# Attention and two MLPs on one core: reciprocal and quotient of the second MLP kept in the PSUM bank of its input product

**Profiler page.** One profiled execution on the slowest core, in us unless ns is written; L12 is line 12 of the kernel. 1 busy time (PEld: TensorE's weight loads), 2 busy tenths in 40 slices (PEclk: granted clock), 3 DMA queues, 4 the chain that ended last, 5 costly groups with the idle time before them and its releaser, 6 DMA issues.

```text
span 652.5 us, 9963 instructions
## 1 busy us (share of the span) xinstructions
PE 619.4 (95%) x3504; PEld 586.2 (90%) x3504; DVE 487.2 (75%) x1056; ACT 345.9 (53%) x838; POOL 208.5 (32%) x217
## 2 busy tenths in 40 slices
PE   5777899999999999999999997899999999999997
PEld 4767899999999999999999996899999999999995
DVE  3877767555666556555555589999999999999995
ACT  4686544343343353342333275666765576567654
POOL 4545984000000000000122356455443334444431
PEclk9898989999999999999999999999999999999999
DMA  8879920221022201200344410000100010001001
GB/s 183 191 186 244 260 59 14 60 60 41 21 60 48 48 17 33 48 1 4 94 130 130 129 33 1 1 2 0 49 1 1 2 49 0 2 1 49 1 1 49
DMA packets 82211, 37.56 MB, mean 58 GB/s; under 512 B 59761, under 2 KB 76145, under 8 KB 81777
## 3 DMA queue, kind: packets, MB, share of 16 engines
q1 hardware_dynamic: 82160, 36.92, 22.2%
HBM read 32.58 MB, written 3.15 MB: 55 GB/s over the span
## 4 chain that ended last, share of the span: by engine, by line
PE 82%; DVE 11%; ACT 2%; issue 1%; ACTq 0%; DVEq 0%
PE acc L852 12%; PE acc L854 12%; PE acc L853 12%; PE hid L852 9%; PE hid L854 9%; PE hid L853 9%; PE att L852 3%; PE att L854 3%; PE att L853 3%; PE att L841 3%; DVE probs L677 2%; PE att L820 2%; PE att L788 1%; PE att L827 1%; DVE poly L767 1%; DVE g_lo L739 1%
## 5 line engine op out<-in xcount | busy, mean ns | idle before, releaser
L852 PE MATMUL hid<-x_hi,w_in_hi 128*128 128x384 f32 x384 | 130.5, 340 | 0.6 <-DVE x_lo L684 0.6
L854 PE MATMUL hid<-x_hi,w_in_lo 128*128 128x384 f32 x384 | 129.6, 338 | 0.0
L853 PE MATMUL hid<-x_lo,w_in_hi 128*128 128x384 f32 x384 | 129.4, 337 | 0.0
L428 POOL TENSOR_TENSOR w_out_lo<-w_out_raw,w_out_hi 128x512 fp32r<-128x512 f32 x32 | 42.8, 1337 | 246.8 <-ACT w_out_hi L456 246.8
L446 POOL TENSOR_SCALAR qpart<-habs,ab 128x384 f32<-128x384 f32 x64 | 52.3, 817 | 137.8 <-ACT poly L601 136.6
L852 PE MATMUL acc<-g_hi,w_out_hi 128*128 128x384 f32 x256 | 90.9, 355 | 0.0
L853 PE MATMUL acc<-g_lo,w_out_hi 128*128 128x384 f32 x256 | 87.0, 340 | 0.0
L854 PE MATMUL acc<-g_hi,w_out_lo 128*128 128x384 f32 x256 | 87.0, 340 | 0.0
L700 DVE TENSOR_TENSOR g_lo<-g_full,g_hi 128x384 fp32r<-128x384 f32 x64 | 41.2, 644 | 55.3 <-ACT g_hi L456 55.1
L852 PE MATMUL acc<-w_out_hi,g_hi 128*128 128x512 f32 x192 | 76.1, 396 | 5.7 <-DVE g_lo L739 5.7
L854 PE MATMUL acc<-w_out_hi,g_lo 128*128 128x512 f32 x192 | 76.1, 396 | 0.0
(11 more groups left out here) (119 smaller groups left out, 1262.0 us busy)
## 6 DMA issues: line engine op xcount, KB each, us to landing
w_in_raw<-in_moe_w_in_dram SPq DMA_DIRECT2D x32, 256.0 KB, 4.1
w_out_raw<-in_moe_w_out_dram SPq DMA_DIRECT2D x16, 512.0 KB, 4.1
vw<-in_v_dram SPq DMA_DIRECT2D x32, 120.0 KB, 2.6
q_raw<-in_q_dram SPq DMA_DIRECT2D x32, 96.0 KB, 2.6
vs_raw<-in_v_dram SPq DMA_DIRECT2D x4, 768.0 KB, 7.4
out_dram<-out_sb SPq DMA_DIRECT2D x12, 256.0 KB, 2.0
k_raw<-in_k_dram SPq DMA_DIRECT2D x16, 104.0 KB
k_raw<-in_k_dram SPq DMA_DIRECT2D x16, 100.0 KB
```

The source lines that it names most:

```text
L428: pool.tensor_tensor(w_out_lo[:, f, :], w_out_raw[:, f, :], w_out_hi[f][:, :].bitcast(F32), ALU.subtract).then_inc(pool_w_out, 1)
L852: pe.matmul(dst, lhs[0], rhs[0], start=start, stop=False)
L853: pe.matmul(dst, lhs[0], rhs[1], start=False, stop=False)
L854: return pe.matmul(dst, lhs[1], rhs[0], start=False, stop=stop)
```

**Old kernel.**

- time, median of 3 runs (lowest to highest): 654.24 us (653.11 to 656.0)
- the profiled execution, span from first to last instruction: 652.5 us
- PE (TensorE matmul) busy: 619.4 us, 95%
- DVE (VectorE) busy: 487.2 us, 75%
- ACT (ScalarE) busy: 345.9 us, 53%
- POOL (GpSimd) busy: 208.5 us, 32%
- granted TensorE clock, mean: 0.992
- chain that ended last: PE 82%, DVE 11%, ACT 2%

**Task.**

```python
def _moe2_ref(x, w_in, w_out, a, b):
    h = x @ w_in
    h2 = h * h
    h3 = h2 * h
    P = a[0] + a[1] * h + a[2] * h2 + a[3] * h3
    Q = 1.0 + np.abs(b[0]) * np.abs(h) + np.abs(b[1]) * h2
    g = P / (Q + 1e-06)
    return (g @ w_out).astype(np.float32)
```

**Patch.**

`recip` is renamed `logq` and holds only the logarithm. The exponential writes 1/Q into the PSUM bank that held h, once P has been made (`dve_c2`). VectorE's Newton correction writes there, and so does the product with P. Both halves of g are then taken from the bank. The bank comes free for the next hidden product after the low half of g (`dve_g2`), no longer after P. The buffer `poly` comes free after the product (`dve_gf`), no longer after the low half.

```diff
--- before.py
+++ after.py
@@ -139,7 +139,7 @@
     poly = place("poly", [P, R3, CH])
     habs = place("habs", [P, 2, CH])
     qpart = place("qpart", [P, 2, CH])
-    recip = place("recip", [P, 2, CH])
+    logq = place("logq", [P, 2, CH])
     newton = place("newton", [P, 2, CH])
     g2_hi = place("g2_hi", [P, R2, CH], F32R)
     g2_lo = place("g2_lo", [P, R2, CH], F32R)
@@ -588,14 +588,14 @@
                 act.wait_ge(dve_gf, e + 1)
                 if e >= R2:
                     act.wait_ge(pe_o2, e - R2 + 1)
-                copy(g2_hi[:, e % R2, :], poly[:, e % R3, :]).then_inc(act_g2, 1)
+                copy(g2_hi[:, e % R2, :], hid2[e % 4][:, 0:CH]).then_inc(act_g2, 1)
 
             for i in range(STEPS + 2):
                 n, f = i // FT, i % FT
                 if i < STEPS:
                     act.wait_ge(pe_h2, i + 1)
                     if i >= R3:
-                        act.wait_ge(dve_g2, i - R3 + 1)
+                        act.wait_ge(dve_gf, i - R3 + 1)
                     hb = hid2[i % 4][:, 0:CH]
                     act.activation(habs[:, i % 2, :], hb, ACT.Abs)
                     act.activation(poly[:, i % R3, :], hb, ACT.Identity, scale=ab[:, 3:4], bias=ab[:, 2:3]).then_inc(act_b, 1)
@@ -607,9 +607,10 @@
 
                     e = i - 1
                     act.wait_ge(pool_q, e + 1)
-                    act.activation(recip[:, e % 2, :], qpart[:, e % 2, :], ACT.Ln, bias=one_eps[:, 0:1]).then_inc(act_ln, 1)
+                    act.activation(logq[:, e % 2, :], qpart[:, e % 2, :], ACT.Ln, bias=one_eps[:, 0:1]).then_inc(act_ln, 1)
                     act.wait_ge(act_ln, e + 1)
-                    act.activation(recip[:, e % 2, :], recip[:, e % 2, :], ACT.Exp, scale=-1.0).then_inc(act_recip, 1)
+                    act.wait_ge(dve_c2, e + 1)
+                    act.activation(hid2[e % 4][:, 0:CH], logq[:, e % 2, :], ACT.Exp, scale=-1.0).then_inc(act_recip, 1)
                 if i >= STEPS:
                     high(i - 2)
                 if 3 <= i < 3 + LW:
@@ -736,7 +737,7 @@
 
             def g2_low(e):
                 dve.wait_ge(act_g2, e + 1)
-                dve.tensor_tensor(g2_lo[:, e % R2, :], poly[:, e % R3, :], g2_hi[:, e % R2, :].bitcast(F32),
+                dve.tensor_tensor(g2_lo[:, e % R2, :], hid2[e % 4][:, 0:CH], g2_hi[:, e % R2, :].bitcast(F32),
                                   ALU.subtract).then_inc(dve_g2, 1)
 
             for i in range(STEPS + 2):
@@ -757,14 +758,14 @@
 
                     e = i - 1
                     dve.wait_ge(act_recip, e + 1)
-                    nw, rc = newton[:, e % 2, :], recip[:, e % 2, :]
+                    nw, rc = newton[:, e % 2, :], hid2[e % 4][:, 0:CH]
                     dve.scalar_tensor_tensor(out=nw, in0=qpart[:, e % 2, :], scalar=one_eps[:, 0:1], in1=rc,
                                              op0=ALU.add, op1=ALU.mult).then_inc(dve_t, 1)
                     dve.wait_ge(dve_t, e + 1)
-                    dve.scalar_tensor_tensor(out=nw, in0=nw, scalar=2.0, in1=rc, op0=ALU.subtract, op1=ALU.mult,
+                    dve.scalar_tensor_tensor(out=rc, in0=nw, scalar=2.0, in1=rc, op0=ALU.subtract, op1=ALU.mult,
                                              reverse0=True).then_inc(dve_u, 1)
                     dve.wait_ge(dve_u, e + 1)
-                    dve.scalar_tensor_tensor(out=poly[:, e % R3, :], in0=poly[:, e % R3, :], scalar=ab[:, 0:1], in1=nw,
+                    dve.scalar_tensor_tensor(out=rc, in0=poly[:, e % R3, :], scalar=ab[:, 0:1], in1=rc,
                                              op0=ALU.add, op1=ALU.mult).then_inc(dve_gf, 1)
                 if 3 <= i < 3 + LW:
                     split_w_in(FT - LW + i - 3)
@@ -907,7 +908,7 @@
                 elif i < 4:
                     pe.wait_ge(dve_h, STEPS - 4 + i + 1)
                 else:
-                    pe.wait_ge(dve_c2, i - 3)
+                    pe.wait_ge(dve_g2, i - 3)
                 hidden(hid2[i % 4], f, n % 2, pe_h2)
 
             def output2(i):
```

**Estimate beforehand.** TensorE was taken to bound the second MLP's steady stretch, VectorE its fill and tail. Gains of 3.0 us in the fill and 1.0 in the tail gave 654.2 - 4.0 = 650.2; predicted 650.4 us, 8 in 10 between 647.5 and 655.0.

**After the run.** New time over old: 0.9911, so faster.

With the change the kernel takes 649.15 us (median of 4 runs, 647.21 to 650.31); the kernel before takes 653.67 us (median of 4). The ratio is 0.9911 with a 95% interval of 0.9887 to 0.9936: 4.2 to 7.4 us faster. The profiled execution took 650.31 us, its span is 648.5.

A forecast was written before the change was run, and what follows sets the result against it.

The forecast's parts named there:

- the sum: Second MLP: 3.0 us gained while VectorE sets the pace at its start, 1.0 at its end; 654.2 - 4.0 = 650.2 us.
- the fill: Start of the second MLP, where TensorE stands for the low half of g: 5.3 us of standing, a gain of 3.0.
- The steady stretch gives nothing: Second MLP's even steps: TensorE sets the pace at 4.2 us a step, so shortening VectorE's work gains nothing.
- Operations with one PSUM operand are not held up by GpSimd, and cost no more: VectorE's moved operations in the second MLP: PSUM forms hold their time, taken at 0.55 to 0.62 us.
- A fill step of 4.8 us: Early second MLP, steps with split weights: 6.1 us shrinks by 1.0 at L761 and 0.3 at L767, still above 4.2.
- The hold of the bank costs, because the hidden product now waits too: Early second MLP: hidden product i waits for g_lo of i-4; over 2 us in hand in even steps, none here.
- 2.3 us of standing: TensorE, early second MLP: g_lo of step 5 ends near 405.8, TensorE there at 403.5; about 2.3 of 5.3 us stay.
- The tail, 1.0 us: End of the second MLP, on VectorE's chain: two g_lo fall from 1.04 to 0.55 us each, gaining 1.0.
- The way to slower: Early second MLP: GpSimd holds up PSUM operands too, hidden product of 2.1 us comes behind g_lo: 656.3 us; slower by over 0.5%: 0.10.

**Why the prediction came true, point by point, and where it was off.**

The time and its direction were forecast: 650.4 us, measured 649.15; a gain of 4.0 us by the sum, measured 4.5 by the medians, 4.2 to 7.4 by the interval of the ratio, 5.5 in the second MLP of the traces. The mechanism was right. Its size was not: against the traces the sum is 1.5 us short, and the term that is short is the fill. That the medians come nearer is in part chance, since single runs spread over 3 us.

The main cause: in the fill of the second MLP, where VectorE sets the pace and TensorE waits for it, VectorE's operations with both operands in SBUF were held up by GpSimd's. With the reciprocal in the PSUM bank the first Newton operation has one SBUF operand and takes 0.60 us beside GpSimd's weight split instead of 1.65. Putting only the reciprocal there shortened the second MLP by 5.2 us, all in the fill; the whole change by 5.5, of which 4.6 lie in the fill and 0.9 in the tail.

**The steady stretch gives nothing: right.** TensorE needs 4.20 us a step before and after, and is busy for 40 of 40 us. VectorE's work there fell from about 38 to 32 or 34 us of 40. With the change in steps 0 to 7 alone the second MLP was 4.6 us shorter. With it from step 8 on alone it was 0.3 shorter, and between the fill and the tail not at all.

**Operations with one PSUM operand are not held up by GpSimd, and cost no more: right.** The forecast took 0.55 to 0.62 us; they took 0.55, 0.56, 0.60 and 0.62. That it is GpSimd which makes the difference, and not SBUF, was shown twice with all operands left in SBUF: with GpSimd's second operation on Q cut to 8 columns the low half of g fell from 1.13 to 0.55 us, and with GpSimd's weight splits moved out of the fill its steps fell from 6.1 to 4.4 us. The Trainium skill, "SBUF — State Buffer", section "SBUF: two separate sides", states it as an exclusive lock between the two engines; the traces agree that one waits for the other, with a held low half of g ending 0.4 us after GpSimd's operation.

**A fill step of 4.8 us: mis-sized.** It took 4.0. The forecast had 1.0 less at the Newton operation and 0.3 at the quotient, and left the weight split at its 1.5 us. But the collisions hang together: the held Newton operation made GpSimd's operations on Q start late, and the second of them then held up the weight split. Without that delay the split meets GpSimd's first operation on Q instead, and it is GpSimd that is held up (1.18 us for 0.66), which costs nothing; the split took 0.69. The terms are 1.04, 0.29 and 0.82 us, together 2.15, and 6.11 to 3.95 is 2.16.

**The hold of the bank costs, because the hidden product now waits too: right in mechanism, mis-sized in what remained.** The later release alone, all operands left in SBUF, made the second MLP 2.1 us longer, the length of one hidden product, once. In the whole change 2.3 us of standing were forecast at the end of the fill, since steps of 4.8 us would fall behind TensorE's 4.2. With steps of 4.0 VectorE catches up instead, and TensorE stands only once, 1.4 us, at its beginning: the hidden product of step 4 waits for the low half of g of step 0. The gain in the fill was forecast as 3.0. TensorE's recorded standing there fell from 5.2 to 1.4, and by the starts of the matmuls the gain is 4.6, since behind each stop the first matmuls were also slower. The hold costs in the whole change too: with the reciprocal alone in the bank, which comes free earlier, the fill gained 5.2.

**The tail, 1.0 us: right, 0.9 measured.** It counted two low halves of g of 1.04 us, each 0.5 shorter, on VectorE's chain, the end of the kernel. TensorE's one stop there, 0.56 us before the last output product, is gone, and its first matmul behind that stop, which came 0.34 us ahead of the next one instead of 0.23, is no longer slow. The change from step 8 on alone has the same 0.9 us in its tail; the 0.3 us that it brought in all are what the hold left of it, which cost 0.6 in the fill. With the change in steps 0 to 7 alone the tail is as before.

**The way to slower did not come about.** It needed PSUM operands to be held up by GpSimd too. Its price was right: the same wait without the gain cost 2.1 us.

**What the prediction did not see:** it took the change as one. The quotient's move, which brings the faster low half of g, alone took as long as before (ratio 1.0004, 0.998 to 1.0028), for it carries the hold and leaves the collision of the Newton operation: its second MLP is 1.5 us shorter than with the hold alone, which had cost 2.1. The reciprocal's move alone needs the bank for a shorter time and reached 0.9925 (0.9895 to 0.9955). With the reciprocal in the bank always and the quotient only from step 56 on, no wait of TensorE is recorded in the second MLP: 5.2 us gained in the fill and 0.9 in the tail, 270.7 us against 271.3. That this beats the change is shown by one trace each; the whole times overlap.

**What to carry to other kernels.**

Look for the stretch where the engine that you relieve sets the pace; here 8 of 64 steps held 4.6 of 5.5 us, and the largest saving by busy time, in the other 56, was worth the 0.9 us of the tail. Where an operation of VectorE with two SBUF operands shows two durations in one kernel, look whether GpSimd works beside the longer ones, as here: put one operand in PSUM, or move GpSimd's work to where there is slack, and expect the next collision to move with the first. Take apart a change that moves several operands: here the second MLP was shortest with the bank held only as long as the costly collision asked, and longer only at the end. A buffer held longer cost nothing in the even stretch, but where its consumer was behind it cost once the work that stood ahead of the old wait.

**What was not expected of the hardware.**

A held operation cost more than its own delay. The first Newton operation lost 1.04 us, but with the reciprocal's move alone the step became 1.66 us shorter, as the weight split behind it fell from 1.50 to 0.68 us with nothing changed in it. The collision there had not gone: GpSimd's first operation on Q, which still met it, took 1.50 us instead of 0.95.

The PSUM bank as an operand or a target cost these operations nothing at 128x384: ScalarE's exponential took 0.50 us into PSUM and 0.53 into SBUF, its copy 0.49 us from PSUM and 0.53 from SBUF, and VectorE's second Newton operation 0.56 us in either place.

After a stop TensorE's first matmul takes longer than its like: 0.51 us against 0.39 for the output product at 410.95 us in the kernel before, and the next matmul starts 0.34 us behind it, not 0.23.
